# The low parts of the token sums: from VectorE to GpSimd, and one rounding a chunk earlier

**Profile.** How to read it: one execution, slowest core, us unless ns; L and a number is a source line. 1 busy time by engine, 2 the same in 40 slices (tenths; PEclk the granted TensorE clock), 3 DMA queues, 4 the chain that set the end, 5 groups by cost and what they waited for, 6 DMA issues and landing times.

```text
span 979.8 us, 17986 instructions
## 1 busy us (share of the span) xinstructions
PE 963.6 (98%) x7563; PEld 867.4 (89%) x7563; DVE 478.5 (49%) x956; ACT 311.3 (32%) x605; POOL 184.1 (19%) x161
## 2 busy tenths in 40 slices
PE   8999999999999999999999999998999999999998
PEld 6999999889899999899999999877889899999997
DVE  6998888851621322222313213553684644645543
ACT  6865757544311111111111112353422212312211
POOL 3653555379600000000000000037000000000000
PEclk9999999999999999999999999999999999999999
DMA  7241333336310010010010110677220020200101
GB/s 233 80 113 48 84 116 94 99 114 209 104 65 1 1 65 1 1 64 0 17 47 0 59 55 25 205 259 290 65 86 1 2 86 1 73 16 1 43 1 43
DMA packets 50023, 70.15 MB, mean 72 GB/s; under 512 B 22944, under 2 KB 23968, under 8 KB 49824
## 3 DMA queue, kind: packets, MB, share of 16 engines
q1 hardware_dynamic: 48224, 62.83, 19.9%
q10 hardware_dynamic: 1728, 6.29, 1.7%
HBM read 50.24 MB, written 18.87 MB: 71 GB/s over the span
## 4 chain that ended last, share of the span: by engine, by line
PE 75%; DVE 2%; DMA 1%; POOL 1%; ACT 1%; issue 0%; DVEq 0%; POOLq 0%
PE mlp_y L1088 7%; PE mlp_y L1089 7%; PE mlp_y L1087 7%; PE mlp_hid L1075 7%; PE mlp_hid L1073 7%; PE mlp_hid L1074 7%; PE mlp_y L1526 5%; PE mlp_y L1527 5%; PE mlp_y L1528 5%; PE mlp_hid L1513 2%; PE mlp_hid L1514 2%; PE mlp_hid L1515 2%; PE mlp_turn L1515 2%; PE mlp_turn L1514 2%; PE mlp_turn L1513 2%; DMA mlp_w_raw<-in_w_mlp 1%
## 5 line engine op out<-in xcount | busy, mean ns | idle before, releaser
L1206 DVE SCALAR_TENSOR_TENSOR mlp_h_lo<-mlp_hid,mlp_h_hi 128x384 fp32r<-128x384 f32 x96 | 53.5, 557 | 250.2 <-ACT mlp_h_hi L1123 250.2
L1123 ACT ACTIVATE mlp_h_hi<-mlp_hid 128x384 fp32r<-128x384 f32 x96 | 47.2, 492 | 287.3 <-PE mlp_hid L1075 287.3
L1073 PE MATMUL mlp_hid<-mlp_ut_hi,mlp_w_hi 128*128 128x384 f32 x384 | 130.7, 340 | 0.0
L1075 PE MATMUL mlp_hid<-mlp_ut_hi,mlp_w_lo 128*128 128x384 f32 x384 | 129.4, 337 | 0.0
L1074 PE MATMUL mlp_hid<-mlp_ut_lo,mlp_w_hi 128*128 128x384 f32 x384 | 128.8, 336 | 0.0
L1087 PE MATMUL mlp_y<-mlp_w_hi,mlp_h_hi 128*128 128x512 f32 x288 | 112.7, 391 | 1.9 <-DVE mlp_h_lo L1206 1.9
L1089 PE MATMUL mlp_y<-mlp_w_hi,mlp_h_lo 128*128 128x512 f32 x288 | 113.9, 396 | 0.0
L1088 PE MATMUL mlp_y<-mlp_w_lo,mlp_h_hi 128*128 128x512 f32 x288 | 113.6, 395 | 0.0
L1447 POOL TENSOR_TENSOR mlp_w_lo<-mlp_w_raw,mlp_w_hi 128x1024 fp32r<-128x1024 f32 x12 | 28.4, 2390 | 394.7 <-DVE tok_x_lo L1927 382.1
L1526 PE MATMUL mlp_y<-mlp_w_hi,mlp_h_hi 128*128 128x512 f32 x216 | 85.4, 395 | 2.9 <-DVE mlp_h_lo L1714 2.9
L1527 PE MATMUL mlp_y<-mlp_w_lo,mlp_h_hi 128*128 128x512 f32 x216 | 84.9, 393 | 0.0
(11 more groups left out here) (209 smaller groups left out, 2143.8 us busy)
## 6 DMA issues: line engine op xcount, KB each, us to landing
mlp_w_raw<-in_w_mlp SPq DMA_DIRECT2D x14, 512.0 KB, 4.4
mlp_w_raw<-in_w_mlp ACTq DMA_DIRECT2D x12, 512.0 KB, 6.9
v<-in_v SPq DMA_DIRECT2D x16, 320.0 KB, 3.7
qk<-in_kT SPq DMA_DIRECT2D x16, 288.0 KB, 4.4
mlp_u<-u_scratch SPq DMA_DIRECT2D x6, 768.0 KB, 4.5
qk<-in_qT SPq DMA_DIRECT2D x15, 288.0 KB, 4.3
u_scratch<-x_all SPq DMA_DIRECT2D x4, 1024.0 KB, 4.7
mlp_u<-u_scratch SPq DMA_DIRECT2D x4, 1024.0 KB, 5.4
```

What stands on the lines that cost most here:

```text
L1073: nc.tensor.matmul(out, w_hi[:, j, col], hi, start=(c == 0), stop=False)
L1075: last = nc.tensor.matmul(out, w_lo[:, nf - 1 - j, col], hi, start=False, stop=(c == DC - 1))
L1123: nc.scalar.activation(h_hi[:, j % 2, :], hid[j % 2][:, 0:BT], ACT.Relu).then_inc(h_rounded, 1)
L1206: nc.vector.scalar_tensor_tensor(out=h_lo[:, j % 2, :], in0=hid[j % 2][:, 0:BT], scalar=0.0, in1=h_hi[:, j % 2, :], op0=ALU.max, op1=ALU.s ...
```

**Starting point.**

- median of 3 runs: 977.85 us
- profiled execution, its time and its span: 981.56 us, 979.8 us
- granted TensorE clock: 0.998
- TensorE busy: 963.6 us (98%)
- VectorE busy: 478.5 us (49%)
- ScalarE busy: 311.3 us (32%)
- GpSimd busy: 184.1 us (19%)
- TensorE busy, 700 to 715 us: 14.31 of 15.00 us
- TensorE busy, 715 to 730 us: 14.13 of 15.00 us
- TensorE busy, each 15 us from 730 to 955 us: 15.00 of 15.00 us
- VectorE busy, 700 to 715 and 715 to 730 us: 12.43 and 12.53 us
- VectorE, the three pieces of `t_lo`, mean of one: 685, 1218, 2284 ns

**Task.**

```python
def _moe2_ref(x, w_tok1, w_tok2, w_ch1, w_ch2):
    ...
    u = x + h.transpose(0, 2, 1)
    h2 = np.maximum(u @ w_ch1, 0.0) @ w_ch2
    return (u + h2).astype(np.float32)
```

**Patch.**

`dve_low`, the three subtractions that make `t_lo`, is taken out of VectorE's program and put at the end of GpSimd's, which until then had made the low parts of the weights (`w_lo`) and then ended. The waits go along: GpSimd waits for its own `w_lo` (`w_split`), for the low parts of the weight sums (`s_split`, whose `raw` and `s1` share memory with the place of the last piece) and for the rounding. In the first handover ScalarE's rounding of `T1` to `T4` moves from behind chunk 9 of block 0 to behind chunk 8.

```diff
--- before.py
+++ after.py
@@ -1446,6 +1446,16 @@
                     pool.wait_ge(done, value)
             nc.gpsimd.tensor_tensor(w_lo[:, nf - 1 - j, :], w_raw[:, j % STAGES, :], w_hi[:, j, :],
                                     ALU.subtract).then_inc(w_split, 1)
+        for k in products_of:
+            for n, (first, sums) in enumerate(((PLACE[B11], slice(B11, B11 + 1)), (PLACE[B21], slice(B21, B22 + 1)),
+                                               (PLACE[T1], slice(T1, T4 + 1)))):
+                if n == 0 and k.n == 1:
+                    pool.wait_ge(w_split, nf)
+                if n == 2 and k.n == 1:
+                    pool.wait_ge(s_split, LATE)
+                pool.wait_ge(t_rounded, 3 * k.n - 2 + n)
+                to = slice(first, first + sums.stop - sums.start)
+                nc.gpsimd.tensor_tensor(t_lo[:, to], t_sum[:, sums], t_hi[:, to], ALU.subtract).then_inc(t_split, 1)
 
     def pe_in(pe, k, c):
 
@@ -1600,7 +1610,7 @@
                 act_in(act, following, j - 3)
             if j == 7:
                 act_round_plain(act, following)
-            if j == 9:
+            if j == 8:
                 act_round_sums(act, following)
             if j >= 3 and j % 2 == 1 and j // 2 - 1 < LATE:
                 act_weight_sums(act, j // 2 - 1)
@@ -1650,16 +1660,6 @@
         dve.wait_ge(t_made, 4 * k.n - 1)
         dve_difference(dve, T4, T2, B21)
 
-    def dve_low(dve, k, which):
-        first, sums = ((PLACE[B11], slice(B11, B11 + 1)), (PLACE[B21], slice(B21, B22 + 1)),
-                       (PLACE[T1], slice(T1, T4 + 1)))[which]
-        if k.n == 1 and which == 2:
-            dve.wait_ge(w_split, nf)
-            dve.wait_ge(s_split, LATE)
-        dve.wait_ge(t_rounded, 3 * k.n - 2 + which)
-        to = slice(first, first + sums.stop - sums.start)
-        nc.vector.tensor_tensor(t_lo[:, to], t_sum[:, sums], t_hi[:, to], ALU.subtract).then_inc(t_split, 1)
-
     def dve_weight_sums(dve, i):
         a11, a12, a21, a22 = (raw[RAW_OF[i]][:, j, c:c + wide] for j in range(2) for c in (0, wide))
         s2, s3, s4 = (s_sum[:, i, n, :] for n in range(3))
@@ -1731,11 +1731,6 @@
                 dve_t1(dve, following)
             if j == 7:
                 dve_t2_to_4(dve, following)
-            if j == 9:
-                dve_low(dve, following, 0)
-                dve_low(dve, following, 1)
-            if j == 10:
-                dve_low(dve, following, 2)
         for t in range(few):
             dve_out(dve, first_block, t)
         for k in products_of:
@@ -1746,16 +1741,11 @@
                 dve_sums(dve, k, i)
                 if k.n == 1 and i < 2:
                     dve_weight_low(dve, LATE + i)
-                if following and i == pairs - 1:
-                    dve_low(dve, following, 0)
-                    dve_low(dve, following, 1)
                 for j in range(2):
                     dve_hidden(dve, k, 2 * i + j, c_sum[:, j, :, :].rearrange("p t s -> p (t s)"))
                 if following and i == 3:
                     dve_t1(dve, following)
                     dve_t2_to_4(dve, following)
-            if following:
-                dve_low(dve, following, 2)
             for t in range(many):
                 dve_out(dve, k, t)
```

**Outcome.** Run time went up by 1.1%.

The changed kernel takes 989.68 us (median of 4 runs, 989.07 to 991.89) against 978.52 us before (4 runs, 977.56 to 981.56): a ratio of 1.0113, with a 95% interval of 1.0085 to 1.0141. It is 11.2 us slower, where 1 us of gain was forecast.

What follows compares the result with a forecast made beforehand. The prediction took TensorE to bound the kernel where the change acts. From 977.85 us it took off about 1.0 us, all in the first handover (0.87 us of idle and another 0.1 us), giving 976.9 us, range 975.6 to 979.4 us.

Steps and rivals of the forecast that it cites:

- no new wait: All four handovers: with GpSimd's subtractions ready before TensorE wants them, no added wait, and no gain in the last three.
- TensorE bounds the stage, and only the first handover, where it idles, can give something back: Last stage: TensorE runs without a gap after 730 us, so only the first handover gains, about 1.0 us.
- VectorE is relieved of 4.1 us per handover: Each handover to a block of products: the change takes 4.1 us of subtractions off VectorE.
- GpSimd needs about 4.8 us for the four sums and is in time: Steady handover: GpSimd's subtraction ends at 782.8 us, TensorE wants it at 784.9, 2.1 us to spare.
- The gap of 0.87 us before the last chunk of block 0 goes: First handover: low part of h ends about 1.1 us earlier, so TensorE's idle 0.87 us goes.
- The moved rounding on ScalarE brings nothing: First handover: rounding still starts at 708.4 us, waiting for VectorE's differences; chunk 9's high part comes some 2.2 us later.
- The way to the slow side: Mutual holding makes the subtraction 9.6 us; TensorE waits 3.8 plus three times 2.7 us, 990 us; slower by over 0.5%: 0.03.

**Why the prediction was wrong.**

**The main cause.** The kernel got 11.2 us slower because VectorE's low part of h, on which TensorE waits, has both operands in SBUF, and is held while GpSimd runs a subtraction on SBUF operands. The step of the prediction that failed is "no new wait": it took every VectorE instruction left to be as fast beside GpSimd's new work as alone, and gave no reason. The low part of the last chunk of blocks 1 to 3 started 0.87 us into a GpSimd subtraction of 4.56 us, took 4.24 us instead of 0.69, ended 0.55 us after GpSimd did, and left TensorE idle for 2.34 us. With nothing changed but the place of the first operand of the last two low parts of blocks 1 to 3, PSUM instead of SBUF, this low part took 0.69 us in the middle of the same GpSimd work and the kernel took 979.45 us, against 989.68 with the change and 978.03 before. With the operands left and GpSimd's long subtraction made to wait until that low part was done, the kernel took 979.55 us. With GpSimd making the token sums' low parts for the three later handovers alone it took 988.24 us: those three hold 10.2 us of the loss.

The Trainium skill, "SBUF — State Buffer", section "Who interferes with whom", states this: a VectorE instruction with two SBUF inputs contends with a GpSimd instruction that reads SBUF, because its second input comes through a read interface that the two engines share; whoever issues first has the shared ports for its whole instruction, and the other is blocked, not slowed. A VectorE instruction with at most one SBUF input doesn't contend, outside VectorE's two-port modes. The runs agree where VectorE is second: 4.24 us for two SBUF inputs, 0.69 us for one. A GpSimd instruction held by VectorE is seen in no run here.

Point by point:

- *TensorE bounds the stage, and only the first handover, where it idles, can give something back (1.0 us).* Right: before the change it idled for 1.56 us there, in two gaps of 0.69 and 0.87 us, and in no other handover. It also meant that there was all the more to lose.
- *VectorE is relieved of 4.1 us per handover.* Wrong in effect. The subtractions left, but the time they took came back as holding: 13.0 us over the 48 low parts of h of 128x512 (46.1 us instead of 33.1), 1.87 us in one low part of the weight sums, and 0.7 us in a weight sum that fell beside GpSimd's weight subtractions (1.09 instead of 0.42 us), 15.6 us of 16.7. VectorE's busy time went from 478.5 to 479.4 us; the removed subtractions had partly overlapped their neighbours in the record.
- *GpSimd needs about 4.8 us for the four sums and is in time.* Right: 4.6 us, done at 781.14, 3.5 us before TensorE began the block, and still 1.15 us before it would have begun without the 2.34 us gap. TensorE never waited for it.
- *The gap of 0.87 us before the last chunk of block 0 goes.* Right, it went. But 1.87 us came in three chunks earlier, where GpSimd's first two pieces held the low part of the weight sums (2.83 us instead of 0.96): the first handover has 2.56 us of idle time instead of 1.56.
- *The moved rounding on ScalarE brings nothing.* Right, within the scatter: with the rounding put back behind chunk 9 the changed kernel took 989.88 us instead of 989.68.
- *The way to the slow side: both engines hold each other up, the subtraction takes 9.6 us, 990 us in all.* The time came out by luck. GpSimd wasn't slowed and TensorE didn't wait for its result; the two engines do get in each other's way, but it is VectorE that is held. The sum looked only at when GpSimd would be done, and not at which VectorE instructions would be issued meanwhile and where their operands lie. Slower by over 0.5% had a chance of 0.03.

The rest is TensorE's clock: after two of the four gaps it was granted at about 0.5 (1.2 GHz of 2.4) for a stretch, 1.7 us lost each time. 8.0 us of added gaps and 3.4 us of clock make 11.4 us, of 11.2 measured.

The trace of before held the warning, in places that the change doesn't touch. Timeline rows of before, VectorE and GpSimd in the Fourier stage, then in the first mixer's channel MLP:

```profile
38.91 0.56 DVE L668 TENSOR_TENSOR fold<-x_all 128x384 f32<-128x384 f32 x1
48.46 0.91 DVE L668 TENSOR_TENSOR fold<-x_all 128x384 f32<-128x384 f32 x1
...
46.14 2.82 POOL L785 TENSOR_TENSOR qk_lo<-qk,qk_hi 128x576 fp32r<-128x576 f32 x2
```

```profile
260.57 0.16 DVE L1158 SCALAR_TENSOR_TENSOR mlp_step<-mlp_step,mlp_var_eps 128x3 f32<-128x3 f32 x1
260.77 2.32 DVE L1161 SCALAR_TENSOR_TENSOR mlp_rstd<-mlp_step,mlp_rstd 128x3 f32<-128x3 f32 x1
...
260.68 2.39 POOL L1035 TENSOR_TENSOR mlp_w_lo<-mlp_w_raw,mlp_w_hi 128x1024 fp32r<-128x1024 f32 x1 [1.93 <-ACT mlp_w_hi L1283]
...
252.32 6.46 DVE L1144 TENSOR_SCALAR mlp_var_eps<-mlp_mean_var 128x2 f32<-128x2 f32 x1
...
246.92 11.83 POOL L1035 TENSOR_TENSOR mlp_w_lo<-mlp_w_raw,mlp_w_hi 128x1024 fp32r<-128x1024 f32 x5
```

The addition at 48.46 has both operands in SBUF, lies across the end of GpSimd's pair (48.96), and takes 0.91 us instead of 0.56. The plainest case is at 260.77: three elements per partition, both inputs in SBUF, issued 0.09 us after a GpSimd subtraction began. It ends 0.02 us after that subtraction and takes 2.32 us, where the other seven of its kind take 0.16.

The row at 252.32 goes further than the account above. This instruction has one input, in SBUF, and the other five of its kind take 0.17 us. Here it takes 6.46 us, and ends 0.03 us after the last of GpSimd's five back-to-back subtractions (258.75), three of which it outlasted; all six traces show it. The statistics instructions just ahead of it, with one input in SBUF as well, kept their 0.69 and 0.17 us beside the same subtractions. So one SBUF input can be enough for a `tensor_scalar`, and a hold can last over several GpSimd instructions. No run here tests why.

Around the start of the last stage of before GpSimd's weight subtractions showed nothing of it: the token MLP's low parts of h that fell beside them (at 667.19 and 668.67, within GpSimd's 663.12 to 672.58) read their first operand from PSUM and kept their 0.69 us.

**What to carry to other kernels.**

Before work goes from VectorE to GpSimd, list the VectorE instructions that will be issued while it runs. In these traces those with both inputs in SBUF waited for the end of the GpSimd instruction, however short they were, and those of two inputs with one in PSUM didn't; a `tensor_scalar` with its only input in SBUF waited too. If one of them feeds the bottleneck, issue it first and let GpSimd wait for it (979.55 us here instead of 989.68), or keep the work where it was. Cutting GpSimd's work into shorter pieces was not tried, and the hold of 6.46 us over three back-to-back subtractions speaks against it unless there is time between the pieces. Read a held instruction by its length (min, median and max of its group), for the profile counts the wait as busy time.

**What the runs showed of the hardware.**

TensorE's clock fell to half after some gaps and not after others of the same length. In the changed kernel it fell after the first (2.56 us) and the last of four (2.34 us), and not after the second and third (2.34 us each). With GpSimd in the later handovers alone it fell after the first and the third long gap. With the PSUM operand it did not fall at all from 700 to 970 us, though the gap of 2.56 us was the same, and with the other order it did after that same gap. In the profiled execution of before it fell at 682 us, at the end of the second of two gaps of 1.43 and 1.33 us. Each fall cost 1.6 or 1.7 us. So equal gaps have unequal prices, and a sum of small gaps is uncertain by as much as the falls that they may bring.
